# Small loads spread over each attention step, with eight of fourteen value blocks made on the chip

**Profile.** One profiled execution on the slowest core, in us unless ns is written; L12 is line 12 of the kernel. 1 busy time (PEld: TensorE's weight loads), 2 busy tenths in 40 slices (PEclk: granted clock), 3 DMA queues, 4 the chain that ended last, 5 costly groups with the idle time before them and its releaser, 6 DMA issues.

```text
span 410.8 us, 9594 instructions
## 1 busy us (share of the span) xinstructions
PE 372.3 (91%) x3946; PEld 276.1 (67%) x3946; DVE 220.2 (54%) x464; ACT 185.8 (45%) x517; POOL 37.0 (9%) x71
## 2 busy tenths in 40 slices
PE   2898789879888889998899999999999999999995
PEld 1566466555655743334677888888888888888884
DVE  1688766875886564522786534434353444434342
ACT  1887555483765211012857343443434343443431
POOL 2313112130330100001111000000000000000000
PEclk9999997996999999999999999999999999999999
DMA  7969958794994998999910000101000010100001
GB/s 194 338 225 356 341 212 272 292 343 130 337 339 129 340 407 310 395 387 388 385 44 2 26 26 2 51 2 51 0 27 26 0 53 0 53 0 26 27 26 53
DMA packets 37884, 67.93 MB, mean 165 GB/s; under 512 B 4560, under 2 KB 15056, under 8 KB 37840
## 3 DMA queue, kind: packets, MB, share of 16 engines
q1 hardware_dynamic: 37840, 67.31, 46.2%
HBM read 62.85 MB, written 4.46 MB: 164 GB/s over the span
## 4 chain that ended last, share of the span: by engine, by line
PE 73%; DVE 8%; ACT 6%; issue 6%; DMA 4%; SPq 1%; POOL 0%; DVEq 0%; ACTq 0%; POOLq 0%
PE bank L661 14%; PE bank L662 14%; PE bank L663 14%; PE bank L548 4%; PE bank L379 4%; PE bank L636 4%; PE bank L576 4%; PE bank L356 3%; PE bank L366 3%; PE bank L424 3%; ACT p_sb L679 2%; DMA v_sb<-v 2%; DMA q_sb<-qT 1%; PE bank L432 1%; PE bank L399 1%
## 5 line engine op out<-in xcount | busy, mean ns | idle before, releaser
L661 PE MATMUL bank<-w_hi,h_hi 128*128 128x512 f32 x272 | 107.2, 394 | 0.7 <-DVE h_lo L1042 0.7
L662 PE MATMUL bank<-w_lo,h_hi 128*128 128x512 f32 x272 | 106.2, 391 | 0.0
L663 PE MATMUL bank<-w_hi,h_lo 128*128 128x512 f32 x272 | 106.1, 390 | 0.0
L781 ACT ACTIVATE relu_sb<-bank 128x512 f32<-128x512 f32 (+1 forms) x72 | 41.3, 573 | 105.3 <-PE bank L636 105.3
L1040 DVE CAST h_hi<-sq_sb 128x512 fp32r<-128x512 f32 (+1 forms) x72 | 29.6, 412 | 103.6 <-ACT sq_sb L785 103.6
L663 PEld LDWEIGHTS bank<-w_hi,h_lo 128*128 128x128 f32 x272 | 51.1, 188 | 10.9
L661 PEld LDWEIGHTS bank<-w_hi,h_hi 128*128 128x128 f32 x272 | 51.1, 188 | 9.7 <-DVE h_lo L1042 1.2
L679 ACT ACTIVATE p_sb<-p_sb,stat 128x128 f32<-128x128 f32 x128 | 49.8, 391 | 16.0 <-DVE stat L807 16.0
L662 PEld LDWEIGHTS bank<-w_lo,h_hi 128*128 128x128 f32 x272 | 51.4, 189 | 8.1
L1042 DVE TENSOR_TENSOR h_lo<-sq_sb,h_hi 128x512 fp32r<-128x512 f32 (+1 forms) x72 | 47.8, 663 | 2.5
L785 ACT ACTIVATE sq_sb<-relu_sb 128x512 f32<-128x512 f32 (+1 forms) x72 | 43.8, 608 | 2.3
(11 more groups left out here) (137 smaller groups left out, 373.7 us busy)
## 6 DMA issues: line engine op xcount, KB each, us to landing
w<-w SPq DMA_DIRECT2D x10, 2048.0 KB, 11.4
v_sb<-v SPq DMA_DIRECT2D x16, 640.0 KB, 6.9
w<-w SPq DMA_DIRECT2D x20, 512.0 KB, 11.3
k_sb<-kT SPq DMA_DIRECT2D x16, 336.0 KB, 5.5
y<-y_sb SPq DMA_DIRECT2D x17, 256.0 KB, 2.0
q_sb<-qT SPq DMA_DIRECT2D x16, 256.0 KB, 6.3
w_in<-w_in SPq DMA_DIRECT2D x4, 1024.0 KB, 14.4
w_raw<-w_out SPq DMA_DIRECT2D x4, 1024.0 KB, 14.5
```

What stands on the lines that cost most here:

```text
L661: pe.matmul(y[:], hh, wh, start=(f == 0), stop=False, skip_group_check=True)
L662: pe.matmul(y[:], hh, wl, start=False, stop=False, skip_group_check=True)
L663: ins = pe.matmul(y[:], hl, wh, start=False, stop=(f == 15), skip_group_check=True)
L781: act.activation(relu_sb[j % 2][:, 0:2 * w], bank[4 + j % 3][:, 0:2 * w], ACT.Relu).then_inc(s_relu, 1)
```

**Starting point.**

- median of 2 timed runs: 407.3 us (405.44 to 409.17)
- profiled execution: its own time, its span: 412.59 us, 410.8 us
- busy PE, DVE, ACT, POOL: 372.3, 220.2, 185.8, 37.0 us
- PE busy in 20:40, 40:60, 60:80, 80:100, 100:120, 120:140: 18.01, 15.37, 18.04, 16.55, 17.30, 17.36 us
- PE clock granted in the same stretches: 1.00, 1.00, 0.83, 0.85, 0.98, 1.00
- all DMA traffic: 67.93 MB
- value loads: 16 of 640 KB, median 6.9 us from issue to landing
- early weight pieces: 2048 KB each

**Reference program.**

```python
k_all = np.concatenate([k_g, k_l], axis=2)          # 32 global and 512 local tokens, 4 x 8 heads of 64
v_all = np.concatenate([v_g, v_l], axis=2)
out_g = sm(scale * q_g @ k_all.T) @ v_all           # global queries see every key
s_ll = np.where(abs(pos[:, None] - pos[None, :]) <= 32, scale * q_l @ k_l.T, -1e9)
a_l = sm(np.concatenate([scale * q_l @ k_g.T, s_ll], axis=-1))
out_l = a_l @ v_all                                 # local queries: globals and a window
x = rows(concatenate([out_g, out_l]))               # 2304 x 512
logits = x @ phi                                    # soft mixture: 8 experts of 4 slots
slot_in = softmax(logits, over tokens).T @ x
slot_out[e] = relu(slot_in[e] @ w1[e]) @ w2[e]      # w1 8 x 512 x 1024, w2 8 x 1024 x 512
x = softmax(logits, over slots) @ slot_out
y = relu(x @ w_in)**2 @ w_out                       # 512 x 2048 x 512
```

**Patch.** Of each unit's values, six windows are loaded instead of ten: windows 0, 3, 6 and 9 in one transfer, 12 and 13 in another. Pool makes the other eight with six copies instead of two, the first five each waiting for the one before: three of 32 rows and one that wraps round fill windows 1, 4, 7 and 10, then the two old ones fill 2, 5, 8 and 11. The seven early weight pieces are split in quarters, two in each of steps 1 to 14. The loads of a step are issued behind events of TensorE in that step: keys and queries of unit step + 3 after the first turn, one quarter after the product with values, one after the second turn, then the values of unit step + 1. Earlier, the values of unit 2 were asked for at the start.

```diff
--- before.py
+++ after.py
@@ -221,25 +221,44 @@
                     sp.wait_ge(s_gpv, (u - VB) // 2 + 1)
                     sp.wait_ge(s_pv, u - VB + 1)
                 src = t["v"][u]
-                sp.dma_start(ap(v_sb[u % VB], 0, [(3 * 128, 5), (1, 256)]),
-                             bass.AP(src.tensor, src.offset, [[NWIN * 128, 128], [3 * 128, 5], [1, 256]])
+                sp.dma_start(ap(v_sb[u % VB], 0, [(3 * 128, 4), (1, 128)]),
+                             bass.AP(src.tensor, src.offset, [[NWIN * 128, 128], [3 * 128, 4], [1, 128]])
                              ).then_inc(l_v[u % VB], 16)
+                sp.dma_start(v_sb[u % VB][:, NWIN - 2:NWIN, :], src[:, NWIN - 2:NWIN, :]).then_inc(l_v[u % VB], 16)
 
             def weight(p):
                 sp.dma_start(w_sb[p][:], t[p[0]][p[1]].rearrange("(c p) f -> p c f", p=128)).then_inc(l_w[p], 16)
 
+            def quarter_weight(n):
+                p, i = pieces[n // 4], n % 4
+                rows = slice(i, i + 1) if p[0] == "w1" else slice(2 * i, 2 * i + 2)
+                n_rows = 128 if p[0] == "w1" else 256
+                sp.dma_start(w_sb[p][:, rows, :], t[p[0]][p[1]][n_rows * i:n_rows * i + n_rows, :]
+                             .rearrange("(c p) f -> p c f", p=128)).then_inc(l_w[p], 16)
+
             sp.dma_start(mask[:], t["mask"]).then_inc(l_mask, 16)
             sp.dma_start(ident[:], t["ident"]).then_inc(l_const, 16)
-            for u in range(NU + 2):
-                if u < NU:
-                    queries_keys(u)
-                if u == 1:
-                    sp.dma_start(fold[:], t["fold"]).then_inc(l_late, 16)
-                    sp.dma_start(phi[:], t["phi"].rearrange("(c p) s -> p c s", p=128)).then_inc(l_late, 16)
-                if (i := turn_of(u, 4, 2, NEARLY)) is not None:
-                    weight(pieces[i])
-                if 1 <= u <= NU:
-                    values(u - 1)
+            queries_keys(0)
+            queries_keys(1)
+            values(0)
+            sp.dma_start(fold[:], t["fold"]).then_inc(l_late, 16)
+            sp.dma_start(phi[:], t["phi"].rearrange("(c p) s -> p c s", p=128)).then_inc(l_late, 16)
+            queries_keys(2)
+            values(1)
+
+            for step in range(NU):
+                sp.wait_ge(s_tr, 2 * step + 1)
+                if step + 3 < NU:
+                    queries_keys(step + 3)
+                if 1 <= step <= 2 * NEARLY:
+                    sp.wait_ge(s_pv, step)
+                    quarter_weight(2 * step - 2)
+                    sp.wait_ge(s_tr, 2 * step + 2)
+                    quarter_weight(2 * step - 1)
+                if 1 <= step < NU - 1:
+                    values(step + 1)
 
             sp.wait_ge(s_gqk, NG)
             sp.wait_ge(s_scores, NU)
@@ -319,7 +338,10 @@
                     return pool.tensor_copy(ap(v, 128 * win_to, [(3 * 128, 4), (1, 128)], row_to, rows),
                                             ap(v, 128 * win, [(3 * 128, 4), (1, 128)], row, rows))
 
-                pool.wait_ge(l_v[u % VB], 16 * (u // VB + 1))
+                pool.wait_ge(l_v[u % VB], 32 * (u // VB + 1))
+                for r in range(3):
+                    shifted(copy(32 * r + 32, 32, 0, 32 * r, 1))
+                shifted(copy(0, 32, 3, 96, 1))
                 shifted(copy(64, 64, 0, 0, 2))
                 copy(0, 64, 3, 64, 2).then_inc(s_v, 1)
                 pool.wait_ge(s_v, u + 1)
@@ -544,7 +566,7 @@
                         for q in range(4):
                             p = ("w1", 4 * hf + q)
                             if i == 0 and c == 0:
-                                pe.wait_ge(l_w[p], 16 * {pieces[8]: 2, pieces[11]: NC}.get(p, 1))
+                                pe.wait_ge(l_w[p], 16 * {pieces[8]: 2, pieces[9]: 1, pieces[10]: 1}.get(p, 4))
                             ins = pe.matmul(bank[i][32 * q:32 * q + 32, :], slot_in[:, c, :],
                                             w_sb[p][:, c, 512 * i:512 * i + 512], start=(c == 0), stop=(c == NC - 1))
                         if c == NC - 1:
@@ -570,7 +592,7 @@
                     for q in range(4):
                         p = ("w2", 4 * hf + q)
                         if hf == 0 and c == 0:
-                            pe.wait_ge(l_w[p], 16)
+                            pe.wait_ge(l_w[p], 16 if p == pieces[7] else 64)
                         if hf == 1 and c % 2 == 0:
                             pe.wait_ge(l_w2[p, c // 2], 16)
                         ins = pe.matmul(bank[5][32 * q:32 * q + 32, :], hT[:, c, 32 * q:32 * q + 32],
```

**After the run.** Slower: a run takes 4.7% more time than it did.

| | before | after |
|---|---|---|
| median | 409.79 us (10 runs) | 428.25 us (11 runs) |
| ratio, 95% interval | | 1.0471 (1.0426 to 1.0516) |
| profiled execution: span, mean clock of PE | 410.8 us, 0.979 | 423.5 us, 0.961 |
| PE busy, and span less busy | 372.3, 38.5 us | 376.4, 47.1 us |
| POOL busy | 37.0 us | 75.9 us |

The change made the kernel slower by 4.7%. Ratios here are of undisturbed executions alone, so they can differ from the quotient of two medians.

What follows compares the result with a forecast made beforehand. The prediction took TensorE, nearly full in attention and tied to its loads, as the bound. 3 to 6 us back, 4 to 6 lost early and about 1 later gave +1 to 2 us: 408.5 us, between 399 and 417.

Steps and rivals of the forecast that it cites:

- The sum: Attention stage: 3 to 6 us back, 4 to 6 us lost early, about 1 us of extra waits later; +1 to 2 us.
- the credit: Attention loads landing 1 to 2 us quicker shrink the waits at 30 us and near 100 us: 3 to 6 us back.
- the length of the chain in the later steps: Value request at 6.3 us into a step, landing 5 us later, copies by 15.3, keys scaled by 16.1 us.
- the wait near 30 us: Early attention: scores waited for a query load until 35.8 us; the wait should shrink, part of the 3 to 6 us back.
- the other place named: Attention near 100 us: a smaller wait that should shrink too, part of the 3 to 6 us back.
- the bound: Attention: two steps cannot be much shorter than 16 us, against 12.9 us for the early pair and 17 us later.
- The early term: Start of attention: two steps near 16 us instead of 12.9, 3 us lost, perhaps twice; 4 to 6 us in the sum.
- a way to be faster: Landings of 4 us or less, no stall, clock full where 0.83 to 0.85: about 398 us; over 2% faster had chance 0.2.

Runs made afterwards that it cites:

- the execution of 417.6 us: Profiled execution of the changed kernel with the next step's values asked for ahead of the two quarter weight pieces; measured 410.81 us, ratio 1.0002 to the kernel before.

**Why the prediction was wrong.**

The forecast was 408.5 us and no change beyond 2%. Measured were 428.25 us against 409.79 us, 4.7% slower.

**The main cause.** The change lengthened one serial chain in front of the scores. In each step the values of the next unit are asked for behind two 512 KB quarters of weights, Pool makes six copies one after the other when they have landed (3.96 us, before the change two in 1.28 us), and only then does it scale the keys that the scores two steps on wait for: 14.6 us in six waits. With the changed kernel and only Pool's order turned round, keys ahead of copies, the ratio to the kernel before was 0.999 (0.994 to 1.004). With Pool's order kept and only the values asked for ahead of the quarters, it was 1.000 (0.995 to 1.005). Either cut of the chain takes back the whole 4.7%, to within about half a per cent. It takes both lengthenings to make the whole of it: the six copies with the old order of loads cost nothing clear of noise, 1.003 (0.999 to 1.0075), and the new order of loads with ten windows and the old two copies about 2%, 1.020 (1.009 to 1.031).

**The sum, term by term.** The forecast was 4 to 6 us lost early, 1 us later, nothing at the end of attention, and 3 to 6 us won back. In the two profiled executions the changed kernel is 4.1 us late at the scores of step 3, loses 2.8 us more up to those of step 14 and 6.8 us more up to the first expert product, and wins back 1.0 us behind it: 12.7 us. The steps that failed are the credit, the missing term for the end, and the length of the chain in the later steps.

**The credit was not to be had.** The sum gave back 3 to 6 us for faster landings. Keys, queries and values did land 2 us sooner. But the wait near 30 us, read from the chain that ended last, was a query load of 5.54 us with TensorE at work beside it: from 28 to 37 us it was busy for 8.79 of 9 us, and it stood still 0.21 us before the scores. Near 100 us, the other place named, it stood still once between 95 and 110 us, for 1.41 us. So there was little idle time to give back. And the keys of the scores at 35.83 us came from Pool at 35.73 us, as late as the queries: a query that lands sooner would not have started them sooner. In the changed kernel the scores there wait 5.20 us, for keys behind Pool's copies.

**The chain was foreseen, its length was not.** The prediction laid it out: request at 6.3 us into a step, landing 5 us later, copies, scaled keys at 16.1 us, so that two steps can't be shorter than about 16 us. In the trace after, the scores of step 1 start at 16.93 us; the values were asked for at 23.46 us (6.5 us into the step), their copies started at 30.06 us (6.6 us later), and the keys were ready at 34.85 us, 17.9 us into the step. The copies (3.96 us) and the request were right. The time from request to copies was mis-sized, 6.6 us instead of 5; over the six chains whose scores then waited it is 5.2 to 6.6 us, 5.9 us on the mean, and the keys are ready 15.8 to 17.9 us into the step. Nothing in the prediction prices the megabyte of quarters just ahead of the values. With the values ahead of the quarters the same landing took 4.5 us. The DMA engines were nearly full while the values landed behind the quarters: from 23.46 to 30.06 us their busy share was 0.97, and they moved 339 GB/s, against 389 GB/s in the expert stage. So what stands ahead in the queue costs its time. The Trainium skill, DMA: Bandwidth & Descriptors, section "Queues, rings and completion order", says that each DMA engine takes the descriptors of a ring in order; the 4.6 and 3.2 us median landings of values behind and ahead of the quarters agree with it.

**Margins were counted as nothing.** Two steps of the kernel before took about 17 us later on, and the bound was 16.1 us, so the prediction gave 1 us for all later steps. One microsecond more between request and copies puts the bound at that pace, and six score groups in the changed kernel wait until 0.1 us behind the keys they need. The distance from step 3 to step 14 grew by 2.8 us.

**The early term was right.** 4 to 6 us were forecast for the start. The scores of step 3 came at 34.95 us instead of 30.84 us, 4.1 us late, those of step 4 at 41.44 us instead of 35.83 us, 5.6 us late. With the third value block alone asked for at the start, as it used to be, they came at 31.08 us, and the ratio fell from 1.047 to 1.029 (1.018 to 1.039).

**The end was forgotten.** The last value block has no later step to hide in. After the change its request went out at 138.81 us behind a global product that ended late, the copies ended at 147.02 us and the product with these values started at 147.08 us; before, it started at 136.06 us and had not waited for Pool, whose two copies were done at 135.4 us. Together with what follows, the stretch from the scores of step 14 to the first expert product grew from 29.8 to 36.6 us. That is 6.8 us, half of the 13.7 us by which the expert stage starts later. The prediction has no term for it: it said only that the stages behind attention keep their length, and from the first expert product on they did (258.0 us before, 257.0 us after).

**The clock can make waits dearer.** The scores that follow the three longest waits took 2.16 or 2.17 us instead of 1.25 us, at a granted clock of 0.50 (1.2 GHz) instead of 1.00 (2.4 GHz). The granted clock was 0.83, 0.91 and 0.83 in the stretches 100:120, 120:140 and 140:160 us, where the kernel before had 0.98, 1.00 and 0.91; it was the other way round in 60:80 and 80:100 us, 0.92 and 0.99 against 0.83 and 0.85. Over the whole span the mean was 0.961 against 0.979. The Trainium skill, TensorE: Matmul & The Clock Gate, Part 1, "What's actually happening", says that the gate follows how busy the array has recently been; the trace agrees: the two levels show in the 2.17 and 1.25 us of the same 56 matmuls, the slow one right after TensorE stood idle. Not every such wait ends so: with the third value block asked for at the start, a wait of 2.98 us was followed by scores in 1.32 us at a clock of 1.00, which is the timeline's figure for the full clock (the chain's is 1.25 us). In the profiled pair TensorE is busy 4.1 us longer for the same 3946 matmuls and idle 8.6 us longer. So about a third of that difference is longer busy time, which for the same matmuls is time at the lower clock. The prediction named the clock only as a way to be faster.

**Not a cause.** Pool's doubled work did not slow its neighbour: the largest group of VectorE in attention took 686 ns on average in both kernels, and Pool's copies 610 ns before and 608 ns after.

**Open.** The profiled pair differs by 12.7 us, the medians by 18.5 us; the one profile lies 2.8 us above its median and the other 3.0 us below, so the account by steps covers 12.7 us, and in which steps the remaining 6 us arise was not traced. The two cures that work alone were not combined, and it is not known why turning Pool's order or the requests takes back everything while the earlier value requests with the quarters still in front stopped at 1.020 (1.012 to 1.028). How much of the gain from asking for values ahead of the quarters is the earlier request, and how much the shorter landing, was not separated either.

**What to carry to other kernels.**

When an engine does several jobs in program order, look at what stands behind the added work in that order: here four more copies delayed not their own consumer but the keys of two steps ahead. Put the input whose consumer comes first at the head of both lists, the engine's program and the load queue; a bulk load goes behind the small ones of its step. Before you credit a faster load, look at how long the engine stood idle there, not at how long the load lasted in the chain that ended last. Where a bound comes within a microsecond or two of the present pace, do not count it as harmless, and give the last turn of a pipeline, where nothing hides a chain, its own term.

**What the runs showed of the hardware.**

A load of 256 KB took 4.6 us in the median to land behind 1 MB of quarters and 3.2 us ahead of them, the 128 KB load right behind it 5.0 and 3.6 us (the second figures are from the execution of 417.6 us). In one such landing behind the quarters, 6.6 us from the request to the first copy, the DMA engines had a busy share of 0.97 and moved 339 GB/s; a mean over 20 us with an empty stretch in it (218 GB/s from 20 to 40 us) hides that. A copy on Pool of 32 rows took as long as one of 64 rows: 64 copies of 32 rows by 512 elements averaged 608 ns, 32 of 64 rows 609 ns, and the 32 of 64 rows before the change 610 ns; here, splitting a move into narrower ones paid the full time for each.
